# Token groups of 432 columns four times and 384, in place of 448 four times and 320

### Which function is being tuned?

```python
def _moe_ref(x, w_theta, w_tok_r, w_tok_i, w_ch):
    theta = x @ w_theta                       # x: 7-tap convolution over tokens of the input
    zr, zi = x * np.cos(theta), x * np.sin(theta)
    y = np.einsum('ts,bsd->btd', w_tok_r, zr) + np.einsum('ts,bsd->btd', w_tok_i, zi)
    u = x + y
    return u + np.maximum(u @ w_ch, 0.0)

def _moe2_ref(x, U, V, w_ch1, w_ch2):
    h = x.transpose(0, 2, 1) @ U @ V
    u = x + h.transpose(0, 2, 1)
    return u + np.maximum(u @ w_ch1, 0.0) @ w_ch2
```

### What was edited?

The width of a token group goes from 448 to 432. Since `width(g)` is min(TW, HALF - g * TW), the groups of a half are 432, 432, 432, 432, 384 in place of 448, 448, 448, 448, 320. The tiles of w in SBUF, and the padded blocks of w in HBM, get rows of 432.

```diff
 HALF = SEQ // 2
 TG = 5
-TW = 448
+TW = 432
 WIN = GW + TAPS - 1
```

### What does the profiler show before the change?

How to read it: one execution, slowest core, us unless ns; L and a number is a source line. 1 busy time by engine, 2 the same in 40 slices (tenths; PEclk the granted TensorE clock), 3 DMA queues, 4 the chain that set the end, 5 groups by cost and what they waited for, 6 DMA issues and landing times.

```text
span 2698.0 us, 35271 instructions
## 1 busy us (share of the span) xinstructions
PE 2691.9 (100%) x14117; PEld 2494.4 (92%) x14117; DVE 2160.8 (80%) x2481; ACT 1082.1 (40%) x1493; POOL 218.4 (8%) x272
## 2 busy tenths in 40 slices
PE   9999999999999999999999999999999999999999
PEld 7999999999999999999999999999999998888888
DVE  7988988899799799888888997997766885665655
ACT  6544433433433333343333334334232663343333
POOL 0111001001011011010010010110110210000000
PEclk9999999999999999999999999999999999999999
DMA  6879678678687687696696686776873210000000
GB/s 219 205 186 229 166 209 197 167 206 195 175 206 188 179 204 178 183 221 162 190 209 166 200 200 175 204 176 176 208 184 109 59 36 25 25 36 34 29 36 32
DMA packets 106642, 417.12 MB, mean 155 GB/s; under 512 B 11408, under 2 KB 33648, under 8 KB 106480
## 3 DMA queue, kind: packets, MB, share of 16 engines
q0 software_dynamic: 35200, 155.73, 32.3%
q1 hardware_dynamic: 71280, 259.14, 27.2%
HBM read 371.57 MB, written 38.93 MB: 152 GB/s over the span
## 4 chain that ended last, share of the span: by engine, by line
PE 99%; DVE 1%; ACT 0%; issue 0%; DMA 0%; DVEq 0%
PE bank L1431 24%; PE bank L1436 24%; PE bank L1432 24%; PE bank L1545 2%; PE bank L1549 2%; PE bank L1547 2%; PE bank L1546 2%; PE bank L1548 2%; PE bank L1568 2%; PE bank L1567 2%; PE bank L1569 2%; PE bank L1574 2%; PE bank L1573 2%; PE bank L1466 1%; PE bank L1376 1%; PE bank L1372 1%
## 5 line engine op out<-in xcount | busy, mean ns | idle before, releaser
L1431 PE MATMUL bank<-w_h,z_op 128*128 128x448 f32 (+1 forms) x3465 | 1227.8, 354 | 0.7 <-ACT z_op L720 0.6
L1432 PE MATMUL bank<-w_l,z_op 128*128 128x448 f32 (+1 forms) x3465 | 1226.4, 354 | 0.0
L1436 PE MATMUL bank<-w_h,z_op 128*128 128x448 f32 (+1 forms) x3465 | 1199.6, 354 | 0.0
L666 ACT ACTIVATE w_h<-w_raw 128x1344 fp32r<-128x1344 f32 (+1 forms) x385 | 486.0, 1262 | 1011.4 <-PE bank L1436 864.7
L1431 PEld LDWEIGHTS bank<-w_h,z_op 128*128 128x128 f32 x3465 | 651.0, 188 | 42.1 <-issue 1.2
L1436 PEld LDWEIGHTS bank<-w_h,z_op 128*128 128x128 f32 x3465 | 650.7, 188 | 41.6
L1432 PEld LDWEIGHTS bank<-w_l,z_op 128*128 128x128 f32 x3465 | 651.0, 188 | 40.7
L1067 DVE TENSOR_TENSOR w_l<-w_raw,w_h 128x1344 fp32r<-128x1344 f32 (+1 forms) x385 | 567.0, 1473 | 62.3 <-ACT w_h L666 61.8
L627 POOL DMA_DIRECT2D w_raw<-in_w_tok x220 | 193.3, 903 | 1843.3 <-DVE w_l L1067 1107.3
L1294 DVE SCALAR_TENSOR_TENSOR hid_l<-bank,hid_h 128x472 fp32r<-128x472 f32 (+1 forms) x216 | 139.8, 647 | 185.5 <-ACT hid_h L920 183.4
L920 ACT ACTIVATE hid_h<-bank 128x472 fp32r<-128x472 f32 (+1 forms) x216 | 121.7, 563 | 278.3 <-PE bank L1549 277.9
(11 more groups left out here) (168 smaller groups left out, 2916.4 us busy)
## 6 DMA issues: line engine op xcount, KB each, us to landing
w_raw<-in_w_tok SPq DMA_DIRECT2D x220, 672.0 KB, 4.7
w_raw<-in_w_tok POOLq DMA_DIRECT2D x220, 672.0 KB, 6.7
z_raw<-z_out SPq DMA_DIRECT2D x85, 576.0 KB, 6.7
z_out<-zf SPq DMA_DIRECT2D x65, 384.0 KB, 5.9
x_win<-in_xin SPq DMA_DIRECT2D x21, 585.0 KB, 7.2
out<-res SPq DMA_DIRECT2D x16, 708.0 KB, 3.1
ends<-u_l POOLq DMA_DIRECT2D x44, 96.0 KB, 2.2
v_raw<-in_v SPq DMA_DIRECT2D x9, 177.0 KB, 3.7
```

The costliest lines, as they stand in the source:

```text
L666: nc.scalar.activation(w_h[:, s % WRING, :, 0:n], w_raw[:, SLOT[s], :, 0:n], ACT.Copy).then_inc(wh_ready, 1)
L1431: mm(to, zh, w_h[:, slot, k, 0:n], start=(k == 0 and not goes_on), stop=False, skip_group_check=goes_on)
L1432: mm(to, zh, w_l[:, slot, k, 0:n], start=False, stop=False, skip_group_check=goes_on)
L1436: return mm(to, zl, w_h[:, slot, k, 0:n], start=False, stop=(k == KC - 1), skip_group_check=goes_on)
```

### What were the times without the change?

| | before |
|---|---|
| time, median of 3 runs | 2700.82 us |
| span of the profiled execution | 2698.0 us |
| PE busy | 2691.9 us (100%) |
| PE weight loads busy | 2494.4 us (92%) |
| DVE busy | 2160.8 us (80%) |
| ACT busy | 1082.1 us (40%) |
| w tile load | 672 KB each, 220 from SyncE and 220 from GpSimd |

### Did it help?

The edit hardly moved the run time (+0.22%).

The kernel after takes 2706.47 us (median of 10 runs, 2706.26 to 2707.07) against 2700.39 us before (10 runs). The ratio is 1.0022, 95% interval 1.0014 to 1.003: it is slower by 6.1 us, where 2691 us and faster were forecast.

What follows compares the result with a forecast made beforehand. TensorE was taken to bound the kernel in the mix. Sets of five matmuls falling from 957.1 to 953.2 ns, times 2,079, save 8 us, or 30 us if the curve bends late; predicted 2691 us, range 2676 to 2700.

Steps and rivals of the forecast that it cites:

- TensorE bounds the mix, and the time is the number of matmuls times the distance of their starts: TensorE in the mix: almost no waits, so time is matmul count, unchanged at 77 x 5 stages of 27, times start distance.
- Only the widths change: Matmuls of the mix: number and summed columns (2112) stay, so a straight-line distance over width would change nothing.
- slightly bent curve over the width: Matmul start distance: a column costs 0.41 ns from 320 to 384 and 0.47 ns from 384 to 448.
- Its term for four matmuls of 432 and one of 384: Five matmuls of the mix, one per group: 957.1 ns before, 953.2 ns after, over 2,079 sets.
- The 8 us gain: Whole mix: 2,079 sets at 953.2 in place of 957.1 ns save 8 us; 30 us if the curve bends late.
- The way to slower that the forecast named: VectorE without slack in 308 shorter stages gives 31 us back, ending at 2724 us; little weight, slower at all 0.06.
- loads of w from HBM of 648 in place of 672 KB would change nothing: Weight loads: they shrink from 672 to 648 KB, but are not on the path, so no time changes.

### Why was the prediction wrong?

The forecast was 2691 us (2676 to 2700) and faster; the kernel took 2706.5 us against 2700.4.

- "TensorE bounds the mix, and the time is the number of matmuls times the distance of their starts": right. PE's waits for z and for evacuations in the mix stay below 1 us, the part behind the mix is unchanged (590.9 and 591.1 us), and the 6.9 us that the matmuls of the mix took more account for the whole growth of the span from 2698.0 to 2704.8 us.
- "Only the widths change", and so the distance is read off a slightly bent curve over the width: this is the step that failed. Its term for four matmuls of 432 and one of 384 was 953.2 ns; 961.75 ns were measured (196.67 and 175.07 ns in place of 195.1 and 172.8). The distance is also a function of the addresses, and TW sets those: it is the row length of the tiles of w. With 1728 in place of 1792 bytes from row to row, the rows no longer lie alike against the blocks of z. The distances, before a cycle of five from 199 to 207 ns that repeats whatever the position in the stage, now go with the position, from 189 to 202 ns by their medians in one buffer slot.
- That is the main cause of the slowdown. With the new widths and the old row distance of 1792 bytes the kernel took 2697.9 us, 8.6 us less than the kernel after, and its matmuls start every 195.8 and 174.1 ns in place of 196.7 and 175.1. The row distance thus costs 8.6 us and the widths alone give about 2 us (ratio to before 0.9991, interval 0.9982 to 1.0001), which leaves the 6 us measured. This split holds for the place where the tiles of w start in the kernel before. With both tiles 64 bytes further up and rows of 1792 bytes, the new widths took 2697.7 us and the old ones 2679.7.
- The 8 us gain was too large on its own terms too: the cost of 384 columns was read from the tail, at 172.8 ns, other tiles at other addresses, and it costs 174.1 ns in the mix with the old row distance; 432 costs 195.8 and not 195.1. Points read at different places don't lie on one curve. The 448 point moved by itself: pushing `w_h` and `w_l` of the kernel before up by 64 bytes brought it from 202.9 to 200.2 ns and the kernel to 2679.7 us; by 128 bytes, to 204.1 ns and 2710.6 us. The bend on which the forecast stood, 0.06 ns a column over 64 columns, is as small as these moves.
- The way to slower that the forecast named, VectorE without slack in the shorter stages (2724 us), did not come about: PE didn't wait for an evacuation at all, and VectorE's busy time in 600 us was 514.6 us against 516.0. The true way to slower, the addresses, was not among the rivals, though the diff's own line on the tiles of w made them move.
- That loads of w from HBM of 648 in place of 672 KB would change nothing fits the runs: PE shows no wait for w before or after. The kernel with the new widths and old rows in SBUF has the small loads too and lies 2 us below before (the interval of the ratio just includes 1); no run changed the loads alone.
- Moving z and w together by 64 bytes gave 2701.2 us, as before, where moving `w_h` and `w_l` alone gave 2679.7. Collisions with VectorE, ScalarE or the DMA queues don't explain it: where VectorE and ScalarE were both idle, 448 columns cost 202.6 ns before, 200.0 ns with `w_h` and `w_l` up by 64 bytes and 204.1 ns with 128, and where no large DMA packet was in flight 202.7, 200.1 and 203.9 ns. It is the place of the moving rows against the stationary blocks that counts. The Trainium skill, page "TensorE: Matmul & The Clock Gate", section "Step-by-step: what each phase is for", states that the moving operand and the weight load have two independent read ports, and that loading the next weights takes no read bandwidth from the running matmul. If that were all, the place of the moving rows against the blocks would not matter; two shifts of the rows against them changed the time, by 20 us down and 10 us up, and the measurement decides. Contention between the two reads would fit; that is argued, as no run took the weight loads away.
- Open stays why an offset of 64 bytes helps 448 columns and not 432: with rows 448 apart, the new widths took 2697.7 us with that offset and 2697.9 us without it. Open too is what sets the length of the cycle.

### What carries over to other kernels?

A constant that sets both a loop's width and the row length of a tile changes two things; keep the row length fixed in one run before the width is judged. Where PE never waits, compare the mean distances of the starts by width, and look at single stages beside the medians, as medians can hide a cycle. Scatter by position isn't proof that the addresses differ: with the moving tiles 128 bytes further up, the medians ran from 200 to 209 ns although all rows lay alike. A pad of 64 bytes between the stationary and the moving tiles is a run worth making by itself, to be repeated after each change of width or layout. A cost curve is only as good as its points are alike in placement: a difference of 1% between two widths can't be read off matmuls of different tiles.

### What did the runs show of the hardware?

A pad of 64 bytes ahead of the moving tiles is worth 0.8% of this kernel (2679.7 against 2700.2 us), one of 128 bytes costs 0.4% (2710.6 us), with the same number of instructions, waits of PE in the mix below 1 us, and a granted clock of 1.00 in all runs. Stages of 320 columns hardly react: 146.9, 147.0 and 147.2 ns with 0, 64 and 128 bytes, where 448 columns have 202.9, 200.2 and 204.1 ns. In the wide stages the starts keep a cycle: of five matmuls in the kernel before (199 to 207 ns, 202.9 on the mean), of three with 64 bytes (202, 200, 198 ns), of five with 128 bytes (196 to 212 ns), of eight for 432 columns with rows of 1792 bytes. With rows of 1728 bytes no cycle of up to ten was found.

A weight load is recorded with 188 ns on the mean, more than the distance of the starts in a stage of 320 (147 ns) or 384 (175 ns), so there the loads overlap one another. The Trainium skill, page "TensorE: Matmul & The Clock Gate", section "Back-to-back issue gap", gives N / 2.4 + 2.5 ns for the distance of isolated matmuls, and says that in a stream with weight loads it counts too little at small N and too much at large N. By that formula an estimate for 448 columns is 189.2 ns and for 320 columns 135.8 ns; this trace has 202.9 and 146.9 ns, 14 and 11 ns more, so here the formula counts too little at both widths.
